# Where TensorE leaves the attention branch, and when the row table is copied, in a fused attention, MoE and channel-mix kernel

**Profile.** One profiled execution on the slowest core, in us unless ns is written; L12 is line 12 of the kernel. 1 busy time (PEld: TensorE's weight loads), 2 busy tenths in 40 slices (PEclk: granted clock), 3 DMA queues, 4 the chain that ended last, 5 costly groups with the idle time before them and its releaser, 6 DMA issues.

```text
span 520.6 us, 9210 instructions
## 1 busy us (share of the span) xinstructions
PE 502.8 (97%) x2884; PEld 428.2 (82%) x2885; DVE 330.0 (63%) x686; ACT 258.5 (50%) x577; POOL 149.2 (29%) x200
## 2 busy tenths in 40 slices
PE   6999999899599999999999999999999999999997
PEld 6788888786488888888888888889889889989985
DVE  2677777766765274829283974658388368459691
ACT  3767576553064282827374865557333362352410
POOL 7066002511033122232221232305153153234300
PEclk9899999999699999999999999999999999999999
DMA  9998556862038146556574894221003002000101
GB/s 157 274 248 174 117 118 178 260 266 101 23 112 313 40 167 236 192 211 237 184 244 160 281 398 170 74 71 60 2 1 122 1 1 89 32 0 0 62 0 62
DMA packets 71862, 70.76 MB, mean 136 GB/s; under 512 B 51008, under 2 KB 51024, under 8 KB 71824
## 3 DMA queue, kind: packets, MB, share of 16 engines
q1 hardware_dynamic: 65232, 54.60, 34.5%
q0 software_dynamic: 3824, 12.35, 6.7%
q10 hardware_dynamic: 2768, 3.35, 2.1%
HBM read 58.74 MB, written 11.54 MB: 135 GB/s over the span
## 4 chain that ended last, share of the span: by engine, by line
PE 90%; DVE 4%; issue 2%; SPq 2%; DMA 1%; ACT 0%; DVEq 0%; ACTq 0%
PE bank_a L1636 10%; PE bank_a L1638 10%; PE bank_a L1637 10%; PE bank_c L1636 8%; PE bank_c L1638 8%; PE bank_c L1637 8%; PE bank_b L1638 4%; PE bank_b L1637 4%; PE bank_b L1636 4%; PE bank_b L1459 4%; PE bank_c L1473 4%; PE bank_b L1666 3%; PE bank_c L1472 3%; PE bank_a L1449 2%; PE bank_t L1412 2%
## 5 line engine op out<-in xcount | busy, mean ns | idle before, releaser
L1266 DVE TENSOR_TENSOR w_lo<-mix_w,w_hi 128x1024 fp32r<-128x1024 f32 x64 | 74.6, 1217 | 0.3 <-ACT w_hi L875 0.2
L875 ACT ACTIVATE w_hi<-mix_w 128x1024 fp32r<-128x1024 f32 x64 | 64.2, 1062 | 12.0 <-issue 12.0
L1636 PE MATMUL bank_c<-w_hi,hid_hi 128*128 128x512 f32 x128 | 52.8, 412 | 0.0
L794 ACT ACTIVATE region<-region,neg_max 128x256 f32<-128x256 f32 (+1 forms) x96 | 46.0, 482 | 12.3 <-DVE neg_max L1049 12.2
L1636 PE MATMUL bank_a<-w_hi,xe_hi 128*128 128x512 f32 x128 | 51.4, 402 | 0.0
L1638 PE MATMUL bank_a<-w_hi,xe_lo 128*128 128x512 f32 x128 | 50.1, 392 | 0.0
L1638 PE MATMUL bank_c<-w_hi,hid_lo 128*128 128x512 f32 x128 | 50.1, 391 | 0.0
L1637 PE MATMUL bank_a<-w_lo,xe_hi 128*128 128x512 f32 x128 | 49.9, 390 | 0.0
L1637 PE MATMUL bank_c<-w_lo,hid_hi 128*128 128x512 f32 x128 | 49.9, 390 | 0.0
L726 POOL DMA_INDIRECT y_tokens<-region,row_out x17 | 24.9, 1462 | 72.4 <-ACT region L915 71.4
L1287 DVE TENSOR_TENSOR hid_lo<-bank_b,hid_hi 128x512 fp32r<-128x512 f32 x32 | 22.1, 692 | 35.5 <-ACT hid_hi L908 18.1
(11 more groups left out here) (312 smaller groups left out, 1221.7 us busy)
## 6 DMA issues: line engine op xcount, KB each, us to landing
mix_w<-in_moe_w SPq DMA_DIRECT2D x64, 512.0 KB, 5.8
region<-in_q SPq DMA_DIRECT2D x16, 192.0 KB, 4.0
region<-in_v SPq DMA_DIRECT2D x16, 192.0 KB, 2.8
x_rows<-x_tok POOLq DMA_DIRECT2D x4, 768.0 KB, 6.3
out<-region SPq DMA_DIRECT2D x12, 256.0 KB, 2.2
region<-in_k SPq DMA_DIRECT2D x15, 192.0 KB, 4.3
region<-y_tokens ACTq DMA_DIRECT2D x9, 256.0 KB, 2.9
mix_w<-in_moe_w_k SPq DMA_DIRECT2D x4, 512.0 KB, 6.6
```

Source lines behind the costliest of these rows:

```text
L794: nc.scalar.activation(src, src, ACT.Exp, bias=neg_max[:, c:c + 1], scale=-1.0, accum_out=row_sum[:, c:c + 1]).then_inc(probs_ready, 1)
L875: nc.scalar.activation(w_hi[s][:, piece(n)], raw[:, piece(n)], ACT.Copy).then_inc(w_hi_split, 1)
L1266: tt(w_lo[s][:, piece(n)], raw[:, piece(n)], w_hi[s][:, piece(n)], ALU.subtract).then_inc(w_split[n], 1)
L1636: mm(out, lhs[0], rhs[0], start=first, stop=False)
```

**Starting point.**

| what | before |
| --- | --- |
| median of 3 runs | 525.51 us (521.56 to 527.18) |
| profiled execution | 522.27 us |
| its span | 520.6 us |
| PE busy | 502.8 us (97%) |
| DVE busy | 330.0 us (63%) |
| ACT busy | 258.5 us (50%) |
| mean granted clock of PE | 0.987 |
| granted clock, 131.4 to 133.3 us | 1.00, with PE idle |
| granted clock, 133.3 to 141.5 us | 0.50 to 0.51 |
| granted clock, 141.5 to 144.2 us | 0.61 |
| granted clock, 144.2 to 150.0 us | 1.00 |

**Reference program.**

```python
def _moe_ref(x, w_gate, w_local, w1, w2):
    logits = np.einsum('bsd,de->bse', x, w_gate)
    local_gate = 1.0 / (1.0 + np.exp(-np.einsum('bsd,de->bse', x, w_local).squeeze(-1)))
    for b in range(B):
        prev_e = -1
        for s in range(S):
            fresh_e = int(np.argmax(logits[b, s]))
            e = fresh_e if s == 0 or local_gate[b, s] < 0.5 else (prev_e if prev_e >= 0 else fresh_e)
            prev_e = e
            p = np.exp(logits[b, s] - logits[b, s].max())
            p /= p.sum() + 1e-09
            h = np.maximum(x[b, s] @ w1[e], 0.0)
            out[b, s] = p[e] * (h @ w2[e])
```

**Modification.** The 24 map products move from `route()`, within the branch, to the code behind the branch. The nine fillers that stood ahead of them are gone; the fillers ahead of the gain products, ahead of the wait for the step table and behind the first tile's transposes go from 5, 5 and 4 to 3, 6 and 3. On DVE the copy of the row table moves ahead of the last two links of the token shares.

```diff
             link(tt(tok_rest[:, :], tok_p[:, :], tok_parts[:, 0, :], ALU.subtract))
             link(nc.vector.tensor_copy(tok_parts[:, 1, :], tok_rest[:, :]))
+            dve.wait_ge(map_done, 1)
+            nc.vector.tensor_copy(rows_i[:, 1:1 + MAPS], map_bank).then_inc(map_set, 1)
             link(tt(tok_rest[:, :], tok_rest[:, :], tok_parts[:, 1, :], ALU.subtract))
             link(nc.vector.tensor_copy(tok_parts[:, 2, :], tok_rest[:, :]))
-
-            dve.wait_ge(map_done, 1)
-            nc.vector.tensor_copy(rows_i[:, 1:1 + MAPS], map_bank).then_inc(map_set, 1)
             for w in range(3):
                 tt(spread[:, 2 + w, :, :], in_tile, per_tile(tok_parts[:, w, :]), ALU.mult).then_inc(shares_set, 1)
...
                 mm(bank_c[:, 0, 0:NT * E], ones[:, :], r_upto.rearrange("p e j -> p (e j)"), start=False, stop=True).then_inc(ranks_done, 1)
-                keep_busy(9, bank_a[:, 0, :])
-
-                pe.wait_ge(spread_set, 2)
-                for j in range(NT):
-                    pe.wait_ge(picks_set, j + 1)
-                    for w in range(2):
-                        last = mm(map_bank, pick[:, j, :], spread[:, w, j, :], start=j + w == 0, stop=j + w == NT)
-                last.then_inc(map_done, 1)
-
...
+            pe.wait_ge(spread_set, 2)
+            for j in range(NT):
+                pe.wait_ge(picks_set, j + 1)
+                for w in range(2):
+                    last = mm(map_bank, pick[:, j, :], spread[:, w, j, :], start=j + w == 0, stop=j + w == NT)
+            last.then_inc(map_done, 1)
             for n in range(PIECES):
                 pe.wait_ge(w_split[n], 1)
-            keep_busy(5)
+            keep_busy(3)
             pe.wait_ge(shares_set, 3)
             for j in range(NT):
                 for w in range(3):
                     last = mm(gain_bank, pick[:, j, :], spread[:, 2 + w, j, :], start=j + w == 0, stop=j + w == NT + 1)
             last.then_inc(gain_done, 1)
-            keep_busy(5)
+            keep_busy(6)
             pe.wait_ge(steps_set, 1)
             tiles = pe.value_load(end_i[0:1, E - 1:E], min_val=NT, max_val=STEPS)
             turn_tile(0)
-            keep_busy(4)
+            keep_busy(3)
```

**Estimate beforehand.** The prediction took PE as the limit where the change acts, about 4.0 us late after leaving the attention branch. Transposes 3.5 to 4.0 us sooner, say 3.7, kept whole, gave 525.5 - 3.7 = 521.8 us, range 518.5 to 525.3.

**After the run.** New time over old: 0.9946, so faster.

The kernel takes 519.92 us (median of 18 runs, 518.63 to 525.07) against 523.13 us before (18 runs). The ratio is 0.9946, with a 95% interval of 0.9925 to 0.9966: 2.8 us faster, between 1.8 and 3.9 us. (The medians lie 3.2 us apart; the ratio is taken over the fast runs alone, without one slow run of 530.99 us before.)

What follows compares the result with a forecast made beforehand.

Steps and rivals of the forecast that it cites:

- The exit costs 3.82 us and fits under DVE's chain: Leaving the attention branch costs PE 3.82 us; moved under DVE's slot links, map products still end near 135.3 us.
- The row copy comes 0.35 us sooner, and the gather with it: Row-table copy, waiting only for the map products, comes some 0.35 us sooner than 135.74; gather lands near 139.95 us.
- The first tile's transposes start 3.5 to 4.0 us sooner, set by the six fillers or the step table: After gain products and six fillers (2.2 to 2.9 us), transposes start between 140.3 and 140.9 us, against 144.36.
- The shift is kept whole behind the transposes: Behind the first tile's transposes PE is busy to the end at full clock, keeping the whole shift, say 3.7 us.
- Behind the first product, the shift is kept: Later part of the same claim: PE stays busy at full clock to the kernel's end, so the shift survives.
- The strongest counter-case, a second exit cost and a cold clock, at 526.6 us: Behind the branch, another 3.8 us exit cost plus about 1 us of half-clock first-tile products would give 526.6 us.

**Why the prediction held, and which terms were off.**

The main cause of the gain is that PE's exit from the attention branch, 3.82 us in the trace before, is now paid while PE would have waited for DVE's slot tables anyway. (Times with a plus sign count from the end of the rank products, the last event ahead of the change; attention ahead of it varies from one execution to the next by more than the gain.) With only the map products moved and the nine fillers ahead of them gone, the first expert product came 2.55 us sooner; with the new filler counts alone, these nine gone too, it came 0.03 us sooner and the 4.07 us wait behind the map products stayed.

The forecast was 3.7 us faster, 525.5 to 521.8 us. Measured were 2.8 us (1.8 to 3.9) and 519.92 us; the traces have 2.46 us. The direction and the main mechanism, the exit hidden under DVE's chain, were right. Two terms of the sum were off: the step table's way to the transposes, and the shift kept whole behind them. The time itself says less than it seems. The range of 518.5 to 525.3 us was wide enough to hold the kernel before too, and the 525.5 us that the sum started from was the median of three runs; from the 523.13 us of eighteen, 3.7 us less is 519.4 us. Point by point:

- **The exit costs 3.82 us and fits under DVE's chain.** Right: the map products end at +5.99 us behind the rank products, before at +6.02. There is hardly room to spare. With nine fillers put back ahead of the exit, in the changed kernel, the last 8 of the 24 map products came late, and the first expert product 0.99 us later.
- **The row copy comes 0.35 us sooner, and the gather with it.** Right, 0.36 us, and worth nothing: with the copy left late and the fillers at 5, 5 and 4, the first expert product came at +13.73 instead of +13.82. The gather was not what came last. The copy even pushes the step table back by 0.06 us.
- **The first tile's transposes start 3.5 to 4.0 us sooner, set by the six fillers or the step table.** They came 3.06 us sooner by the timeline; 0.17 us of the miss is that the forecast counted from 144.36 us in the chain of waits, where the timeline has 144.19. The six fillers cost 2.91 us, the top of the 2.2 to 2.9 us that were expected, since the clock stayed at half speed. But with four of them, which ended 0.87 us sooner, the transposes came only 0.1 us sooner: what came last is the step table and what PE's sequencer (the part of PE that runs its register loads and branches) does behind it, a load of the tile count into a register, 0.86 us from the table's end to the transposes. In the kernel before, that load ran at 142.1 us under a backlog of fillers that kept PE in work to 144.36, and cost nothing. The forecast left it out.
- **The shift is kept whole behind the transposes.** This step failed: PE was not busy all the way behind the transposes, it stood still for 0.61 us ahead of the first expert product. From the transposes to the first expert product it is 1.37 us before and 1.97 us after, so 0.6 us of the shift is given back. Two more register loads, of the step's slot and of its expert, stand behind the loop's entrance; with that of the tile count they start 0.9 us apart, before and after. Before, the last of them ended 1.3 us ahead of the product; after, 0.5 us. When the transposes were put ahead of the step table, they started at +10.90 and their data was ready at +12.2, yet the product stayed at +13.71. In six kernels with the map products behind the branch the product stands 2.73 to 2.96 us behind the end of the step table, whatever the fillers, the copy and the transposes do; where the table came 1.09 us later than in the changed kernel, the product came 0.99 us later.
- **Behind the first product, the shift is kept.** Right: 375.04 us before, 375.08 after.
- **The strongest counter-case, a second exit cost and a cold clock, at 526.6 us.** The wait behind the map products was 0.29 us, and the clock was back at 1.00 at the first expert product, so neither came. Both exist, though: the second piece of instructions delayed 8 products when nine fillers stood ahead of the exit, as I read it, and in the one trace with four fillers instead of six the clock was 0.69 in the first 3 us of expert products and the rest of the span 0.9 us longer.

So the 3.7 us of the sum became 2.46 us: 0.6 us went at the transposes (0.17 us of it by the other way of counting), 0.6 us behind them, both to what PE's sequencer does behind the step table, one thing after another, which a backlog of fillers had hidden. That the data doesn't hold the product is shown, and the sequencer's work is what is left there; how much of it is the loads themselves (0.31 us of each 0.9) and how much the loop's entrance and the branches stays open. What is left between 2.46 us in the traces and 2.8 us in the timed runs is within the interval.

**What to carry to other kernels.**

Leave a runtime branch at the point where the engine has to wait for another one anyway, and keep work off the stretch just ahead of the exit. Before counting on the whole of such a gain, look for the register loads and branches of the sequencer that stand behind the exit: a backlog hides them, and they become the chain once the backlog is gone. Whether filler products that no longer hold anything up earn their place by the clock stays open: with two fewer the clock came back late in one trace (0.69 over the first 3 us of expert products), and with the same four and the transposes put ahead of the step table it was back in time.

**What the hardware showed that I had not expected.**

- The exit's wait is not one block. With nine fillers ahead of it, 16 products behind the branch ran at once and the next 8 stopped until 6.70 us behind the rank products, about 2.8 us after the second piece of instructions had crossed the queue.
- The clock comes back at different times for the same instructions. Two kernels with the same work on PE up to the gain products differed in the five fillers behind them. In the one with the map products moved alone, the windows (clock, DMA share and GB/s at the end of each line) read:

```profile
139.58:141.08 1.50, 1.47 (x13) 0.93 (x9) 1.27 (x10) 0.00 (x0) 0.00 (x0) 0.95 0.38 139
```

  and in the one that has the transposes first besides:

```profile
138.83:140.33 1.50, 1.50 (x13) 1.21 (x9) 1.27 (x10) 0.00 (x0) 0.00 (x0) 0.50 0.43 156
```

  At the same distance from the rank products, +9.5 to +11.0, and after 0.50 in both over the microsecond before, one was granted 0.95 and the other 0.50, that is 2.4 GHz most of the time against 1.2 GHz. The five fillers took 1.44 and 2.36 us. By the Trainium skill ("TensorE: Matmul & The Clock Gate", "What you observe") the moment at which a kernel gets the full clock differs from run to run; these two traces agree. A single trace therefore doesn't price a change whose effect is the clock.
- Three register loads of PE's sequencer, with the loop's entrance and a branch between them, start 0.9 us apart in this stretch, three times what a load itself takes (0.31 us).
